# Mixed block sizes in an expert stage: 47 blocks of 256 tokens and 9 of 128 in place of 55 of 256

**Trace summary.** The page is one execution under the profiler, slowest core; times in us unless marked ns, Lnnn a source line. Parts: engine busy times, 40 slices in busy tenths (PEclk is TensorE's granted clock), DMA queues, the critical chain, the costliest instruction groups (busy, mean ns, idle before and its releaser), DMA issues.

```text
span 1462.6 us, 27267 instructions
## 1 busy us (share of the span) xinstructions
PE 1410.7 (96%) x9048; PEld 1287.7 (88%) x9048; DVE 1088.7 (74%) x1806; ACT 872.3 (60%) x1683; POOL 248.1 (17%) x225
## 2 busy tenths in 40 slices
PE   8998889999899999999999969999999999999998
PEld 7887778999899999999999958888888888888886
DVE  5776776977577677777777748787878787878784
ACT  2564475666576666666666636565656565656563
POOL 2144426553231111111111110000000000000000
PEclk9999999999999999999999989999999999999999
DMA  8324257889776776677767521313121212121211
GB/s 245 95 82 122 105 181 224 273 281 317 253 233 198 231 216 214 223 248 230 221 209 229 189 44 30 58 30 57 29 57 29 54 33 53 33 50 36 49 23 29
DMA packets 208662, 201.49 MB, mean 138 GB/s; under 512 B 189961, under 2 KB 191863, under 8 KB 199992
## 3 DMA queue, kind: packets, MB, share of 16 engines
q1 hardware_dynamic: 198712, 175.45, 42.5%
q0 software_dynamic: 9888, 25.28, 5.2%
HBM read 160.44 MB, written 42.06 MB: 138 GB/s over the span
## 4 chain that ended last, share of the span: by engine, by line
PE 89%; DVE 3%; issue 3%; DMA 2%; SPq 1%; ACT 1%; POOL 0%; POOLq 0%; DVEq 0%; ACTq 0%
PE ps L606 80%; PE ps L633 3%; PE ps L671 3%; DMA we_raw<-w_e 1%; PE ps L658 1%; PE ps L659 1%; DVE we L1098 1%; DMA rows<-xr,pos 1%; DVE zv L1122 0%; DVE zu L1122 0%; SPq L432 0%; SPq L517 0%; DVE ht L1170 0%; PE ps L597 0%; ACT we L792 0%
## 5 line engine op out<-in xcount | busy, mean ns | idle before, releaser
L606 PE MATMUL ps<-x_split,w_split 128*128 128x512 f32 x1440 | 331.9, 390 | 12.8 <-DVE x_split L1224 12.8
L606 PE MATMUL ps<-we,ht 128*128 128x256 f32 x2640 | 329.3, 283 | 4.9 <-DVE ht L1170 4.8
L606 PE MATMUL ps<-xgt,we 128*128 128x256 f32 x2640 | 326.4, 282 | 7.9 <-DVE we L1098 4.3
L606 PEld LDWEIGHTS ps<-x_split,w_split 128*128 128x128 f32 x1440 | 271.3, 188 | 69.5 <-issue 13.0
L606 PEld LDWEIGHTS ps<-we,ht 128*128 128x128 f32 x2640 | 323.0, 190 | 6.3 <-DVE ht L1170 6.1
L606 PEld LDWEIGHTS ps<-xgt,we 128*128 128x128 f32 x2640 | 320.1, 190 | 9.3 <-issue 9.2
L1098 DVE TENSOR_TENSOR we<-we_raw,we 128x1024 fp32r<-128x1024 f32 x220 | 264.0, 1221 | 21.9 <-ACT we L792 21.0
L606 PE MATMUL ps<-k_split,w_split 128*128 128x512 f32 x1152 | 265.0, 389 | 0.0
L1170 DVE SCALAR_TENSOR_TENSOR ht<-ps,ht 128x512 fp32r<-128x512 f32 x220 | 146.3, 686 | 151.7 <-ACT ht L850 133.3
L606 PEld LDWEIGHTS ps<-k_split,w_split 128*128 128x128 f32 x1152 | 216.2, 188 | 44.9
L792 ACT CAST we<-we_raw 128x1024 fp32r<-128x1024 f32 x220 | 224.8, 1046 | 7.6 <-DMA we_raw<-w_e 7.6
(11 more groups left out here) (130 smaller groups left out, 1095.0 us busy)
## 6 DMA issues: line engine op xcount, KB each, us to landing
we_raw<-w_e SPq DMA_DIRECT2D x55, 2048.0 KB
xg<-rows SPq DMA_DIRECT2D x220, 64.0 KB
xm<-moe SPq DMA_DIRECT2D x96, 128.0 KB, 2.8
out<-yc SPq DMA_DIRECT2D x96, 128.0 KB, 2.7
xin<-x SPq DMA_DIRECT2D x15, 768.0 KB, 7.7
rows<-tailc SPq DMA_DIRECT2D x9, 258.0 KB
moe<-yo,meta POOLq DMA_INDIRECT x110
rows<-xr,pos POOLq DMA_INDIRECT x96
```

Source lines behind the costliest of these rows:

```text
L606: ins = mm(o, a(i), b_(k), start=first_ and n == 0, stop=last_ and n == 2)
```

**Old kernel.**

| what | value |
|---|---|
| time, median of 3 | 1460.26 us |
| profiled execution, its own time | 1464.79 us |
| its span | 1462.6 us, granted clock 0.983 |
| PE busy | 1410.7 us, 96% |
| PEld busy | 1287.7 us, 88% |
| DVE busy | 1088.7 us, 74% |
| ACT busy | 872.3 us, 60% |
| POOL busy | 248.1 us, 17% |
| chain that ended last, TensorE's share | 89% |

**Reference program.**

```python
def _attn_ref(x):
    return np.fft.fft(np.fft.fft(x, axis=1), axis=2).real

def _moe_ref(x, expert_emb, tau, w1, w2):            # top expert of 8 for every row
    logits = xn @ en.T / tau                          # normalised rows and embeddings
    expert_idx = np.argmax(logits, axis=1)
    probs = softmax(logits); gate_w = probs[row, expert_idx]
    for e in range(E):
        mask = expert_idx == e
        h = np.maximum(x[mask] @ w1[e], 0.0)          # 256 -> 1024
        out[mask] = gate_w[mask, None] * (h @ w2[e])  # 1024 -> 256

def _moe2_ref(x, mu_k, mu_r, w_k, w_v, w_r):
    xk = mu_k * x + (1.0 - mu_k) * x_prev             # x_prev: the row before, zeros at row 0
    xr = mu_r * x + (1.0 - mu_r) * x_prev
    k = np.maximum(xk @ w_k, 0.0)
    return sigmoid(xr @ w_r) * (k * k @ w_v)
```

**Modification.** The number of blocks becomes 56: 47 of 256 tokens and 9 of 128. Blocks 0 to 17 have 256 tokens; from block 18 on every fourth has 128, up to block 53, inside a hardware loop of 9 rounds of 4 blocks. A small block has up matmuls with 128 moving columns (still 48 of them) and one slice of 128 tokens down (24 matmuls); its weights are loaded and split as those of a large one. Each expert has its whole number of pairs of 128 tokens in large blocks and an odd unit of 128 in a small one; slots of small blocks that are left over take the halves of further large units. Two lists more are made for that on VectorE, in blocks 6 and 7. In the transform, the last chunk of each sequence is copied and folded in two pieces, so that the first feature transform waits for the first alone; the banks of the chunks are shifted, with the waits at the head of a sequence; and the work called `place` and `gate` moves from chunks 5 and 7 to the first two steps. At the head of the channel mixing, the loads of tile 0 are shared by two DMA issuers, its column 0 is set to zero in place of four small loads, and the first matmuls wait for the first channel alone.

```diff
@@ -54,8 +54,12 @@
 CW = (D // P) * F + (F // P) * D + (D // P) * D
 BT = 256
 HB = BT // P
-NB = B * S // BT + E - 1
-TIERS = ((0, 17), (17, 38))
+NS = 9
+NP = (B * S // P + E - 1 - NS) // 2
+NB = NP + NS
+MIX = 4
+TIERS = ((0, 17), (17, NP - 17))
+LIST = TIERS[1][1] + (NS + 1) // 2
 WARM = 3
 F3_FIRST = 4
...
+K_FIRST = 3
...
-        TILE_IN, TILE_OUT = 16 * (2 * P // Q), 16 * (P // Q)
+        FIRST_IN, TILE_IN = 16 * (P // Q), 16 * (2 * P // Q)
+        TILE_OUT = 16 * (P // Q)
...
+        def d_parts(c):
+            cut = 2 * K_FIRST * J
+            return ((0, cut), (cut, KP)) if c == NC - 1 else ((0, KP),)
         def d_bank(c):
-            return 2 * (c % 3)
+            return 2 * ((c + 1) % 3)
...
+        def one(i):
+            return i[1] == MIX - 1 if isinstance(i, tuple) else LEAD <= i < LEAD + MIX * NS and (i - LEAD) % MIX == MIX - 1
+        def tokens(i):
+            return P if one(i) else BT
...
+        def ahead(i, of_pair, of_one):
+            if isinstance(i, tuple):
+                t, r = i
+                return t * ((MIX - 1) * of_pair + of_one) + ((LEAD + min(r, MIX - 1)) * of_pair + r // MIX * of_one)
+            ones = sum(one(k) for k in range(i))
+            return (i - ones) * of_pair + ones * of_one
...
+        def blocks(eng, step):
+            for i in range(LEAD):
                 step(i, i % 2)
-            m = (n - lead - 1) // 2
-            with eng.Fori(0, m) as t:
-                for s in range(2):
-                    step(t * 2 + (lead + s), (lead + s) % 2)
-            for i in range(lead + 2 * m, n):
+            with eng.Fori(0, NS) as t:
+                for r in range(MIX):
+                    step((t, r), r % 2)
+            for i in range(LEAD + MIX * NS, NB):
                 step(i, i % 2)
...
             def load_rows(i, s):
-                r = sp.value_load(row_of[0:1, bass.ds(i, 1)], min_val=0, max_val=E * CAPR)
+                n = tokens(i)
+                r = sp.value_load(row_of[0:1, bass.ds(i, 1)], min_val=0, max_val=XROWS - n)
                 for a in range(P // Q):
-                    sp.dma_start(xg[s][a * Q:(a + 1) * Q].rearrange("i t c f -> i t (c f)"),
-                                 rows[bass.ds(r, BT), a * DC * Q:(a + 1) * DC * Q].rearrange("(t i) f -> i t f", i=Q)
+                    sp.dma_start(xg[s][a * Q:(a + 1) * Q, 0:n // Q].rearrange("i t c f -> i t (c f)"),
+                                 rows[bass.ds(r, n), a * DC * Q:(a + 1) * DC * Q].rearrange("(t i) f -> i t f", i=Q)
...
-            load_c(0, 0)
+            for a in range(2):
+                load_stripe(sp, 0, 0, a)
             load_c(1, 1)
...
-                    if c < 2:
-                        pe.wait_ge(ab_ready[c], ab_count(NK - 1 - c, b - 1))
-                    elif c == 2:
+                    if c in (0, 2):
+                        k2 = NK - 2 if c == 0 else NK - 1
+                        pe.wait_ge(ab_ready[k2 % 2], ab_count(k2, b - 1))
+                    elif c == 1:
                         pe.wait_ge(eo_ready, b * NK + PRIME)
...
-                        for n in range(2):
-                            pe.wait_ge(z_done[n], (b + 1) * (NC // 2))
+                        pe.wait_ge(z_done[0], (b + 1) * (NC // 2))
+                        pe.wait_ge(z_first, b + 1)
...
+                    if k2 == 0:
+                        pe.wait_ge(z_done[1], (b + 1) * (NC // 2))
...
             def up(i, s):
-                pe.wait_ge(m_xt, i + 1)
-                pe.wait_ge(w_low, i * WP + WP // 2)
+                pe.wait_ge(m_xt, at_(i) + 1)
+                pe.wait_ge(w_low, at_(i) * WP + WP // 2)
+                wait(pe, m_hl, ahead(i, FC // 2, FC // 4))
+                n = tokens(i)
+                per = TC // n
                 w1_ = [we[s][:, k, 0:DC * F].rearrange("p (c f) -> p c f", c=DC) for k in range(2)]
                 for f in range(FC):
-                    if f % 2 == 0:
-                        wait(pe, m_hl, (i - 1) * (FC // 2) + (f // 2 + 1))
                     for c in range(DC):
-                        last = mm3(ps[:, f // 2, (f % 2) * BT:(f % 2 + 1) * BT],
+                        last = mm3(ps[:, f // per, (f % per) * n:(f % per + 1) * n],
                                    lambda a: w1_[a][:, c, f * P:(f + 1) * P],
-                                   lambda k: xgt[:, k, c, :], c == 0, c == DC - 1)
-                    if f % 2:
+                                   lambda k: xgt[:, k, c, 0:n], c == 0, c == DC - 1)
+                    if f % per == per - 1:
                         last.then_inc(m_up, 1)
             def down(i, s):
-                pe.wait_ge(w_low, i * WP + WP)
+                pe.wait_ge(w_low, at_(i) * WP + WP)
                 if isinstance(i, int) and i == 0:
                     pe.wait_ge(eo_ready, B * NK + PRIME)
-                wait(pe, m_y, i * HB)
+                wait(pe, m_y, ahead(i, HB, 1))
+                n = tokens(i)
+                per = TC // n
                 w2_ = [we[s][:, k, DC * F:WS].rearrange("p (c d) -> p c d", c=FC) for k in range(2)]
-                for j in range(HB):
+                for j in range(n // P):
                     for f in range(FC):
-                        if j == 0 and f % 2 == 0:
-                            pe.wait_ge(m_hl, i * (FC // 2) + (f // 2 + 1))
+                        if j == 0 and f % per == 0:
+                            pe.wait_ge(m_hl, ahead(i, FC // 2, FC // 4) + (f // per + 1))
                         last = mm3(ps[:, 4 + j, 0:D], lambda a: ht[:, a, f, j * P:(j + 1) * P],
                                    lambda k: w2_[k][:, f, :], f == 0, f == FC - 1)
                     last.then_inc(m_down, 1)
...
             def c_step(t, s):
-                pe.wait_ge(c_xs, t * 2 + 1)
+                pe.wait_ge(c_x0, t + 1)
                 for f in range(FC):
                     wait(pe, c_relu, t * FC + (f - 1))
                     for c in range(DC):
+                        if f == 0 and c == 1:
+                            pe.wait_ge(c_xs, t * 2 + 1)
                         last = mm3(ps[:, 2 + f % 2, :], lambda i: wk[i][:, c, f * P:(f + 1) * P],
                                    lambda k: x_split[:, k, 0, c, :], c == 0, c == DC - 1)
...
-                    copy(d0[c % 2], ps[:, d_bank(c), 0:GC * KP]).then_inc(d0_ready, 1)
+                    for lo, hi in d_parts(c):
+                        copy(d0[c % 2].rearrange("p (g k) -> p g k", g=GC)[:, :, lo:hi],
+                             ps[:, d_bank(c), 0:GC * KP].rearrange("p (g k) -> p g k", g=GC)[:, :, lo:hi]
+                             ).then_inc(d0_ready, 1)
...
             def m_step(i, s):
                 more = not isinstance(i, int) or i + 1 < NB
-                hidden_a(i, 0)
+                for n in range(FC * tokens(i) // TC):
+                    hidden_a(i, n)
+                    if more and n < 2:
+                        w_high_part(after(i), 1 - s, n)
                 if more:
-                    w_high_part(i + 1, 1 - s, 0)
-                hidden_a(i, 1)
-                if more:
-                    w_high_part(i + 1, 1 - s, 1)
-                hidden_a(i, 2)
-                hidden_a(i, 3)
-                if more:
-                    rows_a(i + 1)
-                    w_high_part(i + 1, 1 - s, 2)
-                    w_high_part(i + 1, 1 - s, 3)
+                    rows_a(after(i))
+                    w_high_part(after(i), 1 - s, 2)
+                    w_high_part(after(i), 1 - s, 3)
...
+            blocks(act, m_step)
+            for n in range(2):
+                act.wait_ge(scattered[n], scattered_ahead(NB + (NB - n) % 2, n))
+            for n in range(2):
+                act.wait_ge(s_split[n], len(C_SPLIT_AT))
+            for a in range(2, P // Q):
+                load_stripe(act, 0, 0, a)
...
                 t_link(v.scalar_tensor_tensor(cnt[:], iota_e[0:1, :], -float(CAPR), run[:], ALU.mult, ALU.add))
-                t_link(v.tensor_scalar(quot8[:], cnt[:], 1.0 / BT, (0.5 if last else -0.5) * (BT - 1) / BT, ALU.mult,
+                t_link(v.tensor_scalar(quot8[:], cnt[:], 1.0 / BT, -0.5 / BT if last else -0.5 * (BT - 1) / BT, ALU.mult,
                                        ALU.add))
...
+            def running(n):
+                t_link(copy(sums[0][:, 5:5 + E], n))
                 a, z = sums
                 for sh in (1, 2, 4):
                     t_link(v.tensor_tensor(z[:, 4:5 + E], a[:, 4:5 + E], a[:, 4 - sh:5 + E - sh], ALU.add))
                     a, z = z, a
+                return a
+            def tier_b(last):
+                a = running(avail[:])
                 if not last:
                     t_link(v.tensor_scalar(take[:], a[:, 4:4 + E], -1.0, float(TIERS[0][1]), ALU.mult, ALU.add))
                     t_link(v.scalar_tensor_tensor(take[:], take[:], 0.0, avail[:], ALU.max, ALU.min))
                     t_link(v.tensor_tensor(used[:], used[:], take[:], ALU.add))
```

(157 more changed lines are left out.)

82 lines of the change are left out of this document (46 added, 36 removed).

**After the run.** The edit hardly moved the run time (-0.32%).

| | before | after |
|---|---|---|
| time, median of 11 runs | 1460.26 us (1455.94 to 1461.52) | 1455.05 us (1450.85 to 1459.23) |
| ratio after / before | | 0.9968, 95% interval 0.9953 to 0.9983 |
| span of the profiled execution | 1462.6 us | 1451.5 us |

The change makes the kernel 5 us faster, where 11 us was forecast. Part of that is one stretch between 230 and 241 us in the trace before, in which TensorE, ScalarE and VectorE stood still for several us with no releaser on the core: block 2 took 20.65 us there, 13.19 us in the trace after.

The account below looks back on a forecast made before the run. The prediction took TensorE to bound the expert stage. It summed -8 (block exchange) + 4 (lists) - 4 (transform) - 3 (channel mixing head) = -11 us, to 1449 us, between 1434 and 1467 us.

Parts of the forecast that it names:

- blocks with their lists: Expert stage: exchanging eight large blocks for nine small ones, -8 us, plus 4 us for the two further lists on VectorE.
- the stage then changes by 9 x 9.2 - 8 x 11.4 = -8 us: Expert stage: nine small blocks of 9.2 us replace eight large ones of 11.4 us, a change of -8 us.
- what a stall by extra work on VectorE costs: Expert blocks: a stall on VectorE cost up to 3.6 us before, so 4 us was added for the lists.
- the price of a small block: Expert stage: 115 ns per 128-column up matmul, 8.4 us for TensorE, and 9.2 us per small block from VectorE's work.
- the cost of the two further lists: VectorE in expert blocks with 2 to 3 us of slack: some forty tiny chained operations add 4 us.
- the transform: First feature transforms: two-piece chunk and moved work give back about 4 of 10.2 us waited for the folding.
- the head of the channel mixing: Head of channel mixing: fewer DMA issues in series and waiting for one channel give back about 3 of 12.8 us.
- The strongest way to the other side: Small blocks: 128-column fp32r matmuls take about 210 ns, a block 13 us, the kernel 1484 us; slower had chance 0.20.

**Why the prediction was wrong.**

**The outcome.** The kernel went from 1460.3 to 1455.1 us, because two larger effects nearly cancel: the transform's part alone takes 12 us away (1447.2 against 1459.3 us), and the mixed blocks alone add 10 us (1469.2 against 1459.3 us). The head of the channel mixing alone gives 0.5 us, within noise. The sum of the three, -3 us, agrees with the 5 us measured within the intervals of the runs. The forecast had -4, -4 (blocks with their lists) and -3.

**The step that failed: "the stage then changes by 9 x 9.2 - 8 x 11.4 = -8 us".** Eight large blocks (11.4 us each) were to be replaced by nine small ones (9.2 us each), and every other block was left as it was. The price of a small block was right, the rest was not. Small blocks took 9.14 us, but the large block behind each took 12.6 to 15.9 us in place of 11.45, 18.5 us in all over nine; -8 x 11.45 + 9 x 9.14 + 18.5 is +9 us, and +10 us was measured for the blocks alone. The reason is the order on SyncE, which issues these loads one after another. The weights for block i+2 could be asked for at about the start of block i, but their load stood behind the metadata load of block i+1, which waits until the previous block's results have been scattered. So it was issued 4.8 to 5.1 us into most small blocks (6.6 and 6.0 us into the first and the last), and then took 8 us. That is 13 us from the start of block i to the landing. Before, the block itself took 11.45 us and ScalarE wanted the weights 2.2 us into the next, so the load was just in time, at no visible cost; behind a block of 9.14 us it is late. With the two loads exchanged the blocks behind small ones take 11.55 us, the whole change takes 1437.7 us, and the blocks alone fall from 1469.2 to 1452.2 us. The same exchange in the kernel of large blocks alone changes nothing (ratio 0.9997, 0.9984 to 1.0009), so it is the short block that exposes the order, and neither the bandwidth of the transfers nor VectorE's work.

The trace before held a sign of it. The forecast took TensorE's longest wait for VectorE's hidden part `ht`, 3.6 us, as what a stall by extra work on VectorE costs. It was a late weight load: it ends at 376.6 us, in block 13, behind this row.

```profile
373.63 1.04 ACT L792 CAST we<-we_raw 128x1024 fp32r<-128x1024 f32 x1 [5.03 <-DMA we_raw<-w_e]
```

**Right: the price of a small block.** The forecast took 115 ns for an up matmul of 128 columns, from an 8-column one at 119 ns, and 9.2 us for the block. Measured: 111 ns from start to start (114 ns with the tail of the last one) and 9.14 us. From start to start the 8-column matmuls too take 112 ns, so that going from 128 columns to 8 would gain nothing more; 256 columns take 119 ns. That the weight load sets this floor fits, since it is the same in all three, but was not tried apart. The gain of a small block is the 24 down matmuls that fall away. That a small block takes 9.14 us and not the 8.4 us of TensorE's own work was forecast from VectorE, and TensorE does wait 0.56 us for VectorE's rows at its end; but VectorE also stood 4.16 us waiting for ScalarE, so its load alone does not explain the 9.14 us. The Trainium skill, "TensorE: Matmul & The Clock Gate", section "LDWEIGHTS (loading the stationary operand)", gives the load as the number of its columns divided by 1.2 GHz, which for 128 columns is an estimate of 107 ns. The 111 ns measured per matmul lie 4% above it. With the weight load issued first, the kernel with the blocks alone took 7 us less than before (1452.2 against 1459.5 us), where -8 us was the forecast for the exchange without the lists.

**Wrong, by 4 us: the cost of the two further lists.** They were to stall VectorE's partners for 4 us. The first takes VectorE 3.5 us between blocks 6 and 7, the second 3.1 us between blocks 7 and 8, and these blocks took 11.45, 11.57 and 11.39 us: 0.1 us in all. The work fitted into slack.

**Right mechanism, size too small by a factor of three: the transform.** The waits at the first feature transform fell from 10.2 to 3.4 us, which is 6.8 us by itself where 4 were forecast. The rest was not thought of: behind each such wait the granted clock fell (0.84 and 0.73 in the two stretches of 4 us around the first, 0.50 in the worst), so that a stretch of 4 us held 18 matmuls instead of 26, though TensorE was busy throughout. From the head of sequence 1 to the first expert matmul the trace takes 150.4 us at a mean clock of 0.95 before, and 137.8 us at 1.00 with the transform's part alone: 12.6 us less. The waits are 6.8 us of it; the other 5.8 us go with the clock. With the waits kept and filled with useless matmuls, the clock behind them stayed at 1.00 and the kernel gained 3.3 us (0.9976, 0.9961 to 0.9991), although the clock fell elsewhere in that trace. The Trainium skill, on the same page in "What's actually happening", says that the clock follows how busy TensorE has lately been, and switches between a level of 1.2 and one of 2.4 GHz; the 0.50 and the 1.00 of the rows are these two levels.

**Wrong, by 2 to 3 us: the head of the channel mixing.** Fewer issues in series were to give about 3 us. The wait fell from 12.8 to 11.8 us in the traces (to 11.0 us with this part alone), and the part alone gave 0.5 us in time (0.9998, 0.9983 to 1.0013). The issues ahead of the last load shrank from 3.4 to 0.4 us, but the load then took 4.15 us to land where the last small one had taken 1.95 us; that they land later because they now move together is argued from the chain, and not tried alone.

**The strongest way to the other side** was a lower rate of fp32r matmuls with 128 columns, about 210 ns each. It did not occur. The blocks did turn out slower, by another way that the forecast did not name.

**What to carry to other kernels.**

When a block gets shorter, look at every transfer that is issued a fixed time after the block's start, and add the issue delay to the landing time: what was just in time for the long block is late behind the short one, and the loss shows in the block after it. On an in-order issuer, put a long load that others wait for ahead of a small one that must itself wait for something. A wait of TensorE can cost a slow stretch behind it on top of its own length, so count the matmuls per microsecond behind a wait and not the wait alone. And measure what a matmul with half the columns costs before counting on it: here it took 111 ns in place of 119.

**What was unexpected of the hardware.**

- Added work made the kernel faster: twelve useless matmuls in each of three waits gained 3.3 us (1456.2 against 1459.4 us), as the granted clock behind them no longer fell to 0.50 and 0.76.
- Shorter waits did not keep the clock by themselves: with waits of 2.2 to 2.4 us in place of 3.4 us it still fell at two of the three waits, to 0.57 and 0.63 in the lowest stretches of one trace and 0.73 and 0.78 in those of the other. With waits of 1.1 us it stayed at 1.00.
- A heap of transfers in blocks 11 and 12 cost about 9 us by the medians (7.3 us in the lengths of blocks 12 and 13), by one late weight load and the lower clock behind it. The same bytes, spread over blocks 9 to 14, cost nothing that shows in the lengths of the blocks.
